# Feed-forward layers: when the parts of the next weight are made, on ScalarE and on VectorE

**Profiler page.** How to read it: one execution, slowest core, us unless ns; L and a number is a source line. 1 busy time by engine, 2 the same in 40 slices (tenths; PEclk the granted TensorE clock), 3 DMA queues, 4 the chain that set the end, 5 groups by cost and what they waited for, 6 DMA issues and landing times.

```text
span 1122.7 us, 19735 instructions
## 1 busy us (share of the span) xinstructions
PE 1005.9 (90%) x7702; PEld 863.8 (77%) x7702; DVE 729.7 (65%) x1644; ACT 431.2 (38%) x926; POOL 227.3 (20%) x349
## 2 busy tenths in 40 slices
PE   5658999999988989888999978888888889899998
PEld 2126666666667989888899968888888889788887
DVE  7847788778777867768745567576767675912210
ACT  6846777777751111111145541313131313412210
POOL 0014665555581211111010221111111110000000
PEclk9868999999998999999999989999999999999999
DMA  7741626453330130120333202220203022742421
GB/s 228 243 132 36 207 74 193 139 172 115 100 115 1 62 113 24 59 64 1 118 113 96 69 20 87 64 102 22 103 20 104 21 84 87 254 133 98 150 85 38
DMA packets 79933, 110.82 MB, mean 99 GB/s; under 512 B 8928, under 2 KB 50528, under 8 KB 79840
## 3 DMA queue, kind: packets, MB, share of 16 engines
q1 hardware_dynamic: 79840, 109.56, 30.3%
HBM read 67.97 MB, written 41.56 MB: 98 GB/s over the span
## 4 chain that ended last, share of the span: by engine, by line
PE 73%; DVE 16%; issue 3%; POOL 1%; ACT 1%; DMA 1%; DVEq 0%; POOLq 0%; ACTq 0%
PE bank L1443 39%; PE bank L1479 13%; PE at_score L598 9%; PE bank L1462 5%; PE at_out L614 5%; DVE at_prob L461 3%; DVE u_r L1200 2%; DVE u_lo L898 2%; DVE at_prob_rem L461 2%; DVE t_lo L791 2%; PE at_turn_lower L568 1%; DVE u_w L1214 1%; DMA h_raw<-scratch_h 1%; DVE u_r L1225 0%; DVE u_tmp L1216 0%
## 5 line engine op out<-in xcount | busy, mean ns | idle before, releaser
L1443 PE MATMUL bank<-t_hi,u_hi 128*128 128x288 f32 x1176 | 363.0, 309 | 58.7 <-DVE u_lo L898 48.5
L1443 PE MATMUL bank<-t_hi,u_lo 128*128 128x288 f32 x1176 | 359.0, 305 | 0.0
L1443 PE MATMUL bank<-t_lo,u_hi 128*128 128x288 f32 x1176 | 357.5, 304 | 0.0
L1443 PEld LDWEIGHTS bank<-t_hi,u_hi 128*128 128x128 f32 x1176 | 232.2, 197 | 65.5 <-DVE u_lo L898 52.5
L1443 PEld LDWEIGHTS bank<-t_lo,u_hi 128*128 128x128 f32 x1176 | 233.1, 198 | 0.0
L1443 PEld LDWEIGHTS bank<-t_hi,u_lo 128*128 128x128 f32 x1176 | 232.3, 198 | 0.0
L1312 ACT COPY u_p<-bank 128x288 f32<-128x288 f32 x84 | 33.5, 398 | 338.7 <-PE bank L1443 338.7
L598 PE MATMUL at_score<-ai_qkv 64*128 64x288 f32 x640 | 105.6, 450 | 21.6 <-DVE at_low L461 15.5
L461 DVE CUSTOM_DVE_ANT_0 at_prob<-at_score,ai_bias 128x576 f32<-128x576 f32 x128 | 91.8, 754 | 41.8 <-PE at_score L598 41.7
L598 PEld LDWEIGHTS at_score<-ai_qkv 64*128 64x128 f32 x640 | 59.4, 196 | 68.2 <-DVE at_low L461 46.5
L437 POOL TENSOR_SCALAR at_prob<-at_prob,at_rinv 128x576 f32<-128x576 f32 x128 | 94.0, 747 | 84.6 <-DVE at_rinv L471 84.4
(11 more groups left out here) (100 smaller groups left out, 1648.0 us busy)
## 6 DMA issues: line engine op xcount, KB each, us to landing
ai_qkv<-in_qkv SPq DMA_DIRECT2D x16, 928.0 KB, 5.3
scratch_g<-u_r SPq DMA_DIRECT2D x24, 576.0 KB, 2.9
g_raw<-scratch_g SPq DMA_DIRECT2D x9, 1536.0 KB, 6.8
scratch_bias<-bias_out SPq DMA_DIRECT2D x36, 295.5 KB, 3.3
scratch_h<-u_r SPq DMA_DIRECT2D x12, 576.0 KB, 2.9
h_raw<-scratch_h SPq DMA_DIRECT2D x8, 864.0 KB, 4.5
ai_bias<-scratch_bias SPq DMA_DIRECT2D x16, 288.0 KB, 3.9
u_raw<-in_moe_w SPq DMA_DIRECT2D x36, 128.0 KB, 3.1
```

The source lines that it names most:

```text
L1443: last = nc.tensor.matmul(to, w[:, weight, kt], t[c][:, act, kt], start=(kt == 0 and s == 0), stop=(kt == 1 and s == 2))
```

**Starting point.**

| | before |
|---|---|
| median of 3 runs | 1125.1 us |
| profiled execution, its own time | 1124.51 us |
| span of the profiled execution | 1122.7 us |
| TensorE matmul busy | 1005.9 us, 90% |
| TensorE weight load busy | 863.8 us, 77% |
| VectorE busy | 729.7 us, 65% |
| ScalarE busy | 431.2 us, 38% |
| GpSimd busy | 227.3 us, 20% |
| matmuls of the sets, L1443 | 3528 recorded, idle before them 58.7 us |
| mean granted clock of TensorE | 0.956 |

**Computes.**

```python
def _moe_ref(x, w1, w2, w3, w_out):          # w1, w2, w3: 512 x 768
    h = np.maximum(np.maximum(x @ w1, x @ w2), x @ w3)
    return (h @ w_out).astype(np.float32)

def _moe2_ref(x, w_gate, w_val, w_out):      # w_gate, w_val: 512 x 1536
    gate = 1.0 / (1.0 + np.exp(-(x @ w_gate)))
    val = x @ w_val
    return (gate * val @ w_out).astype(np.float32)

def reference(**kwargs):
    ...
    attn_out = _attn_ref(**attn_kwargs)
    B, H, S, D = attn_out.shape
    x = np.ascontiguousarray(attn_out.transpose(0, 2, 1, 3)).reshape(B * S, H * D)
    x = _moe_ref(x=x, **moe_kwargs)
    return _moe2_ref(x=x, **moe2_kwargs)
```

**Patch.** The seven sums of a set are cut into three functions, `begin` (the first sum), `middle` (three sums) and `end` (the other three and the joining); their operations and waits are the same and in the same order. The low and high parts of weight i + 1, until now one behind each of the four sets of weight i, become two behind the first set, one behind the second and one behind the third. In the second layer ScalarE makes the high parts ahead of a set's sigmoids instead of behind them. Parts of the activations of chunks 2 and 3 and of the down weights `dn` are moved between sets too; for chunk 3 three steps of low parts stand between the pieces of set 4's sums.

```diff
--- before.py
+++ after.py
@@ -1180,15 +1180,42 @@
     def vector(dve):
         op = nc.vector.tensor_tensor
 
-        def combine(u, n, alu):
+        def targets(u, n):
+
+            i, c = u.order[n]
+            to = [u.part(c, k) for k in range(4)]
+            return to, (to if i % u.M == 0 else [t[:] for t in u.tmp])
+
+        def begin(u, n):
+
+            b = bank[4 * (n % 2) + 1][:, 0:HALF]
+            dve.wait_ge(u.p1_done, n + 1)
+            dve.wait_ge(u.prod, u.prod_of(n, 1))
+            op(u.u2[:], u.p1[n % 2][:], b, ALU.add).then_inc(u.u2_done, 1)
+
+        def middle(u, n):
+
+            i, c = u.order[n]
+            cc, d = (t[:, 0:HALF] for t in bank[4 * (n % 2) + 2:4 * (n % 2) + 4])
+            to, new = targets(u, n)
+            dve.wait_ge(u.prod, u.prod_of(n, 2))
+            dve.wait_ge(u.u2_done, n + 1)
+            op(u.v[:], u.u2[:], cc, ALU.add).then_inc(u.v_done, 1)
+            if i % u.M == 0:
+
+                wait(dve, u.r_stored[c], 16 * (i // u.M))
+            dve.wait_ge(u.prod, u.prod_of(n, 3))
+            op(u.w[:], u.u2[:], d, ALU.add).then_inc(u.w_done, 1)
+            dve.wait_ge(u.v_done, n + 1)
+            op(new[3], u.v[:], d, ALU.add).then_inc(u.c22_done, 1)
+
+        def end(u, n, alu):
 
             i, c = u.order[n]
             j, m = divmod(i, u.M)
             a, b, cc, d = (t[:, 0:HALF] for t in bank[4 * (n % 2):4 * (n % 2) + 4])
-            p1, u2, v, w = u.p1[n % 2][:], u.u2[:], u.v[:], u.w[:]
             first, last = m == 0, m == u.M - 1
-            to = [u.part(c, k) for k in range(4)]
-            new = to if first else [t[:] for t in u.tmp]
+            to, new = targets(u, n)
 
             def finish(k):
 
@@ -1201,28 +1228,15 @@
                 if last:
                     done.then_inc(u.r_done, 1)
 
-            dve.wait_ge(u.p1_done, n + 1)
-            dve.wait_ge(u.prod, u.prod_of(n, 1))
-            op(u2, p1, b, ALU.add).then_inc(u.u2_done, 1)
-            dve.wait_ge(u.prod, u.prod_of(n, 2))
-            dve.wait_ge(u.u2_done, n + 1)
-            op(v, u2, cc, ALU.add).then_inc(u.v_done, 1)
-            if first:
-
-                wait(dve, u.r_stored[c], 16 * j)
-            dve.wait_ge(u.prod, u.prod_of(n, 3))
-            op(w, u2, d, ALU.add).then_inc(u.w_done, 1)
-            dve.wait_ge(u.v_done, n + 1)
-            op(new[3], v, d, ALU.add).then_inc(u.c22_done, 1)
             dve.wait_ge(u.prod, u.prod_of(n, 4))
-            op(new[0], p1, a, ALU.add).then_inc(u.c11_done, 1)
+            op(new[0], u.p1[n % 2][:], a, ALU.add).then_inc(u.c11_done, 1)
             finish(3)
             dve.wait_ge(u.prod, u.prod_of(n, 5))
-            op(new[1], v, cc, ALU.add).then_inc(u.c12_done, 1)
+            op(new[1], u.v[:], cc, ALU.add).then_inc(u.c12_done, 1)
             finish(0)
             dve.wait_ge(u.prod, u.prod_of(n, 6))
             dve.wait_ge(u.w_done, n + 1)
-            op(new[2], w, d, ALU.add).then_inc(u.c21_done, 1)
+            op(new[2], u.w[:], d, ALU.add).then_inc(u.c21_done, 1)
             finish(1)
             finish(2)
 
@@ -1247,23 +1261,36 @@
 
         for step in range(acts.STEPS):
             acts.low(dve, 1, x_raw[1], step, 0)
+        def act_lows(c, x, steps, layer):
+            for step in steps:
+                acts.low(dve, c, x, step, layer)
+
         for n, (i, c) in enumerate(up.order):
-            combine(up, n, ALU.max)
-            for step in {0: (0, 1), 1: (2,), 2: (3, 4, 5)}.get(n, ()):
-                acts.low(dve, 2, x_raw[2], step, 0)
-            for step in {3: (0, 1), 4: (2, 3, 4, 5)}.get(n, ()):
-                acts.low(dve, 3, x_raw[3], step, 0)
+            begin(up, n)
+            if n == 4:
+                act_lows(3, x_raw[3], (2,), 0)
+            middle(up, n)
+            if n == 4:
+                act_lows(3, x_raw[3], (3, 4, 5), 0)
+            end(up, n, ALU.max)
+            if n < 4:
+                act_lows(2, x_raw[2], ((0,), (1, 2), (3, 4), (5,))[n], 0)
+            if n == 3:
+                act_lows(3, x_raw[3], (0, 1), 0)
             if n == EARLY - 2:
                 for part in range(4):
                     up.weight_low(dve, 2, part)
             if n >= EARLY and i + 1 < up.N:
-                up.weight_low(dve, i + 1, c)
+                for part in ((0, 1), (2,), (3,), ())[c]:
+                    up.weight_low(dve, i + 1, part)
             if i == up.N - 2:
-                dn_low(c)
-            if i == up.N - 1 and c == 0:
-                dn_low(4)
-            if i == up.N - 1 and c == 2:
-                h_low(0, 0)
+                for f in ((), (0,), (), (1, 2))[c]:
+                    dn_low(f)
+            if i == up.N - 1:
+                for f in ((3,), (4,), (), ())[c]:
+                    dn_low(f)
+                if c == 2:
+                    h_low(0, 0)
         dn_low(5)
         h_low(0, 2)
         h_low(0, 4)
@@ -1283,18 +1310,20 @@
                 for part in range(4):
                     up2.weight_low(dve, 0, part)
         for n, (i, c) in enumerate(up2.order):
-            combine(up2, n, ALU.mult)
-            for step in {0: (0,), 1: (1, 2), 2: (3, 4, 5)}.get(n, ()):
-                acts.low(dve, CH - 1, y, step, 1)
-            if i == 0 and c >= 2:
-                up2.weight_low(dve, 1, 2 * c - 4)
-                up2.weight_low(dve, 1, 2 * c - 3)
+            begin(up2, n)
+            middle(up2, n)
+            end(up2, n, ALU.mult)
+            if i == 0:
+                act_lows(CH - 1, y, ((0, 1), (2, 3), (4, 5), ())[c], 1)
+                for part in ((), (), (0, 1), (2, 3))[c]:
+                    up2.weight_low(dve, 1, part)
             if 0 < i < up2.N - 1:
-                up2.weight_low(dve, i + 1, c)
+                for part in ((0, 1), (2,), (3,), ())[c]:
+                    up2.weight_low(dve, i + 1, part)
             if i in (4, 6, 8) and c == 3:
                 dn2_low(i // 2 - 2)
             if i == up2.N - 1:
-                for f in {0: (), 1: (3, 4), 2: (5, 6), 3: (7, 8)}[c]:
+                for f in ((), (3, 4), (5, 6), (7, 8))[c]:
                     dn2_low(f)
         g_low(0)
         for f in range(9, KF2):
@@ -1361,13 +1390,16 @@
                 for part in range(4):
                     up.weight_high(act, 2, part)
             if n >= EARLY and i + 1 < up.N:
-                up.weight_high(act, i + 1, c)
+                for part in ((0, 1), (2,), (3,), ())[c]:
+                    up.weight_high(act, i + 1, part)
             if i == up.N - 2:
-                dn_high(c)
-            if i == up.N - 1 and c == 0:
-                dn_high(4)
-            if i == up.N - 1 and c == 2:
-                h_high(0, 0)
+                for f in ((), (0,), (), (1, 2))[c]:
+                    dn_high(f)
+            if i == up.N - 1:
+                for f in ((3,), (4,), (), ())[c]:
+                    dn_high(f)
+                if c == 2:
+                    h_high(0, 0)
         h_high(0, 2)
         h_high(0, 4)
         dn_high(5)
@@ -1387,26 +1419,26 @@
                 for part in range(4):
                     up2.weight_high(act, 0, part)
         for n, (i, c) in enumerate(up2.order):
-            j, m = divmod(i, up2.M)
             take_first(up2, n)
-            if m == 0:
+            if i == 0:
+                if c == 0:
+                    act.wait_ge(y_taken, KD * Q)
+                for step in ((0, 1, 2), (3, 4, 5), (), ())[c]:
+                    acts.high(act, CH - 1, y, step, 1)
+                for part in ((), (), (0, 1), (2, 3))[c]:
+                    up2.weight_high(act, 1, part)
+            if 0 < i < up2.N - 1:
+                for part in ((0, 1), (2,), (3,), ())[c]:
+                    up2.weight_high(act, i + 1, part)
+            if i in (4, 6, 8) and c == 3:
+                dn2_high(i // 2 - 2)
+            if i == up2.N - 1:
+                for f in ((), (3, 4), (5, 6), (7, 8))[c]:
+                    dn2_high(f)
+            if i % up2.M == 0:
                 for k, done in ((3, up2.c22_done), (0, up2.c11_done), (1, up2.c12_done), (2, up2.c21_done)):
                     act.wait_ge(done, n + 1)
                     nc.scalar.activation(up2.part(c, k), up2.part(c, k), ACT.Sigmoid).then_inc(up2.gated, 1)
-            for step in {0: (0, 1, 2), 1: (3, 4, 5)}.get(n, ()):
-                if step == 0:
-                    act.wait_ge(y_taken, KD * Q)
-                acts.high(act, CH - 1, y, step, 1)
-            if i == 0 and c >= 2:
-                up2.weight_high(act, 1, 2 * c - 4)
-                up2.weight_high(act, 1, 2 * c - 3)
-            if 0 < i < up2.N - 1:
-                up2.weight_high(act, i + 1, c)
-            if i in (4, 6, 8) and c == 3:
-                dn2_high(i // 2 - 2)
-            if i == up2.N - 1:
-                for f in {0: (), 1: (3, 4), 2: (5, 6), 3: (7, 8)}[c]:
-                    dn2_high(f)
         g_high(0)
         for f in range(9, KF2):
             dn2_high(f)
```

**Effect.** The edit saved 6.7% of the run time.

The kernel after took 1049.65 us, the median of 4 runs (1047.18 to 1052.62), against 1125.64 us for the kernel before beside it (1124.58 to 1126.37): 76 us less, a ratio of 0.9327 with a 95% interval of 0.9299 to 0.9355. The forecast was 1064 us, 61 us less, with a range of 1050 to 1082 us. That the time is a third of a microsecond under the range is chance (the same kernel, run once more later, took 1050.97 us); that it is 15 us more than forecast is not.

The account below looks back on a forecast made before the run. TensorE was taken as the bound, broken by waits at weight switches. 44.5 us of waiting plus 19 us of clock minus 2 us gave about 61 us less: 1064 us, range 1050 to 1082 us.

Parts of the forecast that it names:

- The wait: At weight switches in both layers: 17 TensorE waits, 48.5 us; one, taken as 4.0 us, stays and 44.5 us go.
- The clock: After switches TensorE's granted clock falls; without the waits an estimated 1.2 us a switch, 16 switches, 19 us is gained.
- the estimate from two switches: Clock 0.69 over 5.5 us after one switch, 1.7 us lost, and 1.00 after another; 1.2 us a switch estimated.
- The new wait in the first layer's start: Chunk 2's last activation low part comes just ahead of the set needing it: a charge of some 2 us.
- The way to the slower side: VectorE falls behind in sets with parts; TensorE waits 1.5 us in three of four: 1140 us; chance of slower 0.03.
- the fourth set, without a part, gives the time back: VectorE needs 5.5 us behind a weight's first set, at the edge of a set's time; the part-free fourth set compensates.

Follow-up runs that it names:

- better start of the second layer: Kernel after, with weight 1's parts and chunk 3's low parts made sooner in the second layer's first four sets: 1043.77 us, ratio 0.9287.

**Why the prediction was right in its mechanism and too small in its size.**

The forecast was 1064 us, 61 us less than 1125 us, with a range of 1050 to 1082 us; the kernel took 1049.65 us, 76 us less. That the time fell just under the range is chance, since the same kernel took 1050.97 us when it was run again. That the gain was a quarter larger than forecast is not.

The main cause of the 76 us is that the last low part of the next weight no longer stands behind the sums of a weight's fourth set. With the weights' parts moved alone, the kernel before went from 1124.1 to 1056.1 us; with nothing but the fourth low part put back behind the fourth set, the kernel after went to 1108.2 us.

**The wait: right.** The forecast took 44.5 us of waiting off, from 17 waits of 48.5 us in all, one of which would stay. The idle time before the sets' matmuls fell from 58.7 to 11.7 us, by 47.0 us, and one wait for a low part stayed, of 2.6 us. The forecast had it at 4.0, and with ScalarE's old order put back it was 4.0 again.

**The clock: right in kind, undersized.** The forecast had 1.2 us a switch for the fall of TensorE's clock, 19 us. By the mean granted clock of the stretches (0.96, 0.92 and 0.94 before, 1.00, 0.97 and 1.00 after) it was 26 us, or 1.6 us a switch, and TensorE's busy time fell by as much, from 1005.9 to 978.8 us. The step that failed is this term, and in it the estimate from two switches, one that lost 1.7 us and one that lost nothing: 1.2 us was taken between the two, as if falls and no falls were nearly as common, but the clock fell behind 14 of the 17 waits, and at 12 of them it was 0.72 over the next 6 us, which is 1.7 us each. The mean clock over a whole stretch could have been read from the trace, 0.94 over 261 us, and would have given 15.7 us for that stretch alone. That the fall comes from the standing still was shown by filling the waits of the kernel before with 340 matmuls whose results are thrown away: 18.7 us less, net of the time by which the fills lengthened some stops, with the clock at 1.00 over 230 and 166 us of the two layers. The Trainium skill, on the page "TensorE: Matmul & The Clock Gate", section "HAM oscillation — how this bites in real kernels", describes the same pattern, a matmul kernel that waits between its tiles and starts each of them at the lower clock; this case's traces agree in kind, with 0.94 over 261 us where TensorE waits at each switch and 1.00 where it does not.

**ScalarE's order: left out.** The forecast's sum had no term for the high parts ahead of the sigmoids. In the first sets of the second layer ScalarE also makes the high parts of the last chunk of the activations; behind the sigmoids they delayed its copy of the next set's first product (7.35 us from one copy to the next in place of 5.6). With that order alone put back the kernel after took 1055.6 us in place of some 1051 us: 3.6 us by the ratios, with an uncertainty of nearly the same size, and 3.3 us in the traces of the layer's first eight sets. Together with chunk 3's low parts, spread more evenly over the same sets, the start of the second layer gave back 5.3 us beyond what an average steady switch did (9.6 less 4.3 us). These microseconds are part of the waiting and of the clock above, and don't come on top of them.

**The new wait in the first layer's start: right net, and undersized by itself.** The forecast charged 2 us because chunk 2's last low part now comes just ahead of the set that needs it. The first eight sets took 0.9 us more (53.4 to 54.3 us in the traces; 1.7 us more by the mean of six traces with the old order and five with the new), and with the chunks' parts put back the time was the same (1051.4 us against 1051.0 us). Chunk 2's new order alone cost 4.9 us in the traces, and the other half of the piece, chunk 3's steps between the pieces of the fifth set's sums, gave 3.8 us of it back: with this half kept and chunk 2's parts put back, together with a better start of the second layer, the kernel took 1037.7 us, 6 us less than with the better start of the second layer alone (1043.8 us).

The sum of the profiled executions closes with two terms: 47.0 us less waiting and 26.6 us less slow work are the 73.6 us by which the span fell. Against the forecast's 61.5 us (44.5 + 19 - 2) that is 2.5 us more waiting and 7.6 us more for the clock; the last 2 us are the charge for the first layer's start, which these two terms already hold. ScalarE's order is no third term: it lies in the same two. The clock is thus the largest part of the miss, and the omission of ScalarE's order, some 3 us, the next.

**The way to the slower side: not taken, but the margin was real.** The forecast's fear was that VectorE, loaded to a set's length, would make TensorE wait in three sets of four. After the change TensorE has no wait in the steady stretches. With one scratch operation of 0.4 us more on VectorE in 76 sets the kernel lost 12 us, 8.7 us of it at the starts of the two layers and the rest in the first set of a weight; with two it lost 27 us, 16 of them in the steady stretches. The forecast's reading that the fourth set, without a part, gives the time back is what holds here: in the steady stretch only the first set of a weight that follows a joining one grew with one operation more, from 5.6 to 6.0 us.

**What made the wait as long as it was.** In the kernel before GpSimd made the sums for the weight after next at the very moment of a switch, and two of VectorE's joining operations took 1.68 us there and 0.82 us elsewhere. With GpSimd's sums moved one set later, and nothing else, the kernel before took 1107.8 us, 16.3 us less. The Trainium skill says on the page "SBUF — State Buffer", section "Who interferes with whom", that a VectorE instruction with two SBUF inputs contends with a GpSimd instruction that reads SBUF, and that one with a single SBUF input, outside the two-port modes, does not. The traces agree: beside GpSimd's sums the joining operations (two SBUF tiles) doubled, while the next set's first sum (one tile and a bank) took 0.44 us beside them after the change and 0.45 us without them. The change does not remove this contention; after it the two joining operations at a switch take 1.71 us. It moves the low part, which has two SBUF inputs too, out of its reach (0.68 us in place of 1.21 us), and TensorE has no wait left there.

**What to carry to other kernels.**

- Where operands are made one step ahead by another engine, let nothing be due behind the last step's own results: make the parts behind the earlier steps, even if that fills these to the brim, and leave the last step empty. One operation for each of 16 weights, 0.7 us long where nothing waits for it and 1.0 to 1.2 us in the wrong place, cost 57 us here.
- A short wait of TensorE that comes back regularly costs more than its length. Price it by the mean granted clock over the whole stretch, 0.94 in this case, and not by one or two switches. When a sum is closed afterwards, waiting and slow work are the whole of it: a cause that acts through them isn't added again.
- Before the next rework of a steady loop, list the time from one step to the next over the whole layer. Here the steady sets were at 5.6 us within 0.05 us, and what was found to be left lay in the first sets of each layer, where 13 us more were to be had.

**What the runs showed of the hardware.**

- Whether the clock fell behind a stop of TensorE went with the length of the stop, but not by it alone. In three kernels with the low part behind the fourth set (the kernel before, the kernel after with this part put back, and the kernel before with GpSimd's sums later) it stayed at 1.00 in the 6 us behind all 11 stops of 1.15 to 1.48 us, and fell behind all 18 of 3.26 us or more. Between them both happened: in the third kernel it fell behind four stops of 1.89 us and stayed behind five of the same length, and in the first it stayed at 1.00 behind one of 2.84 us and fell behind the three others of 2.84 us. What decides it there was not tried.
- With TensorE busy throughout, the copies of a set's first product came 5.6 us apart for the last 28 sets of the first layer, so 42 matmuls of 288 columns at 0.133 us each, beside VectorE at 84% of the time, GpSimd's sums and 70 GB/s of transfers. A stretch of the second layer is much the same, with VectorE at 80% (length, then busy us and matmuls of TensorE, its weight loads, VectorE, ScalarE and GpSimd, the granted clock, DMA share, GB/s):

```profile
736.00:781.00 45.00, 45.00 (x340) 45.00 (x339) 35.97 (x82) 14.03 (x35) 6.83 (x10) 1.00 0.24 77
```
